# Identity transposes in TensorE's gaps, an attention loop written out, and a first expert split by VectorE alone

**Profile.** How to read it: one execution, slowest core, us unless ns; L and a number is a source line. 1 busy time by engine, 2 the same in 40 slices (tenths; PEclk the granted TensorE clock), 3 DMA queues, 4 the chain that set the end, 5 groups by cost and what they waited for, 6 DMA issues and landing times.

```text
span 1472.3 us, 18360 instructions
## 1 busy us (share of the span) xinstructions
PE 1405.0 (95%) x6817; PEld 1166.3 (79%) x6818; DVE 519.6 (35%) x934; ACT 355.9 (24%) x627; POOL 233.7 (16%) x253
## 2 busy tenths in 40 slices
PE   5999669999698999999999999999999999999999
PEld 4899458888467888888888888888888888888887
DVE  7887563242354222222222222222222222222222
ACT  4788432242231111111211111120111111121110
POOL 2121112222312021111202111110201111120200
PEclk9999979999799999999999999999999999999999
DMA  5351344121401010000001010000101000000001
GB/s 104 79 114 51 130 152 148 43 100 43 164 0 46 12 57 29 29 29 29 28 28 57 1 56 28 28 28 28 57 0 57 28 28 28 28 29 28 1 16 71
DMA packets 70451, 74.27 MB, mean 50 GB/s; under 512 B 42640, under 2 KB 42640, under 8 KB 70416
## 3 DMA queue, kind: packets, MB, share of 16 engines
q1 hardware_dynamic: 64800, 65.35, 13.9%
q0 software_dynamic: 2576, 8.39, 1.7%
q10 hardware_dynamic: 3040, 0.06, 0.1%
HBM read 63.30 MB, written 10.49 MB: 50 GB/s over the span
## 4 chain that ended last, share of the span: by engine, by line
PE 91%; DVE 4%; issue 3%; DMA 1%; POOL 1%; ACT 0%; SPq 0%; POOLq 0%; DVEq 0%
PE ps L1751 35%; PE ps L1721 35%; PE ps L1618 6%; PE ps L1640 5%; PE ps L1451 2%; PE ps L1410 1%; PE ps L1380 1%; PE ps L1627 1%; PE ps L1445 1%; PE ps L1365 1%; PE ps L1555 1%; PE ps L1393 1%; POOL wsplit L676 1%; DMA v_all<-in_v_dram 1%; PE ps L1598 0%
## 5 line engine op out<-in xcount | busy, mean ns | idle before, releaser
L1721 PE MATMUL ps<-x_hi,wsplit 128*128 128x512 f32 x1536 | 484.0, 390 | 1.4 <-DVE x_lo L1271 1.4
L1751 PE MATMUL ps<-wsplit,h_hi 128*128 128x512 f32 x1536 | 474.6, 390 | 0.0
L1721 PEld LDWEIGHTS ps<-x_hi,wsplit 128*128 128x128 f32 x1536 | 289.1, 188 | 61.6 <-DVE x_lo L1271 1.8
L1751 PEld LDWEIGHTS ps<-wsplit,h_hi 128*128 128x128 f32 x1536 | 289.1, 188 | 59.9
L853 ACT ACTIVATE h_hi<-ps 128x512 fp32r<-128x512 f32 x192 | 114.8, 598 | 866.7 <-PE ps L1721 866.7
L1751 PE MATMUL ps<-wsplit,h_lo 128*128 128x512 f32 x768 | 299.5, 390 | 0.0
L1721 PE MATMUL ps<-x_lo,wsplit 128*128 128x512 f32 x768 | 299.3, 390 | 0.0
L676 POOL TENSOR_TENSOR wsplit<-stage,wsplit 128x2048 fp32r<-128x2048 f32 x32 | 147.1, 4597 | 820.6 <-ACT wsplit L849 820.6
L1294 DVE SCALAR_TENSOR_TENSOR h_lo<-ps,h_hi 128x512 fp32r<-128x512 f32 x192 | 132.8, 692 | 404.8 <-ACT h_hi L853 404.6
L1336 DVE SCALAR_TENSOR_TENSOR acc<-ps,mix,acc 128x512 f32<-128x512 f32 x192 | 144.0, 751 | 347.8 <-PE ps L1751 347.8
L1751 PEld LDWEIGHTS ps<-wsplit,h_lo 128*128 128x128 f32 x768 | 144.6, 188 | 30.0
(11 more groups left out here) (238 smaller groups left out, 953.7 us busy)
## 6 DMA issues: line engine op xcount, KB each, us to landing
stage<-in_moe_w_dram SPq DMA_DIRECT2D x40, 1024.0 KB, 5.0
first_raw<-in_moe_w_dram SPq DMA_DIRECT2D x4, 1024.0 KB, 9.2
q_raw<-in_q_dram SPq DMA_DIRECT2D x12, 256.0 KB, 3.1
k_raw<-in_k_dram SPq DMA_DIRECT2D x12, 256.0 KB, 4.0
v_all<-in_v_dram SPq DMA_DIRECT2D x12, 256.0 KB, 4.2
x_rows_dram<-x_rows SPq DMA_DIRECT2D x12, 256.0 KB, 3.9
y_rows<-y_rows_dram SPq DMA_DIRECT2D x12, 256.0 KB, 5.0
out_dram<-acc SPq DMA_DIRECT2D x12, 256.0 KB, 2.0
```

The costliest lines, as they stand in the source:

```text
L1721: last = pe.matmul(ps[:, f, :], w_part[:, ws], x_part[:, kc, toks], start=(kc == 0 and n == 0), stop=(kc == KD - 1 and n == 2))
L1751: last = pe.matmul(ps[:, 4 + t, :], h_part[:, s % 2, kc, ts], w_part[:, ks], start=(kc == 0 and n == 0), stop=(kc == 3 and n == 2))
```

**Old kernel.**

| what | us |
|---|---|
| median of 3 runs (lowest, highest) | 1473.39 (1472.08, 1476.71) |
| the profiled execution, its own time | 1474.07 |
| span of the profiled execution | 1472.3 |
| PE busy | 1405.0 |
| DVE busy | 519.6 |
| ACT busy | 355.9 |
| POOL busy | 233.7 |

**Reference program.**

```python
scores = np.where(is_sink | in_window, scale * q @ k.T, -1e9)   # B=2, H=8, S=768, D=64, window 128, 4 sinks
x = softmax(scores) @ v                                          # 1536 tokens x 512
...
logits = x @ w_gate + modality_bias[modality_id]                 # layer 2: 8 experts, F = 1024
e_idx = np.argmax(logits, axis=1)
out[mask] = gate_w[mask, None] * (np.maximum(x[mask] @ w1[e], 0.0) @ w2[e])
...
for _ in range(8):                                               # layer 3: all experts for all tokens
    P /= P.sum(1, keepdims=True) + 1e-09
    P /= P.sum(0, keepdims=True) + 1e-09
    P *= N / E
out += P[:, e:e + 1] * (np.maximum(x @ w1[e], 0.0) @ w2[e])
```

**Modification.** A helper `keep_busy(n, bank)` issues n transposes of the 128x128 identity into a PSUM bank; their output is read by nobody. It is called at eight places of PE's stream: 48 before the first `transpose_qk`, 6 after it, 12 before the first `scores`, 14 after the second, 12 in the first step after `transpose_p` (behind a wait for the second mask), 24 before the third `prefix`, 60 after it, and 30 after the list products. The attention loop of four rounds is written out on PE, ACT, DVE and POOL. POOL's subtraction for chunk 0 and its semaphore are gone. DVE does all four, two before the two `x_lo` and two behind, each counting one.

```diff
-            with pool.Fori(0, TILES // 2 - 2) as r:
-                attention_copies(r)
+            for i in range(1, TILES // 2 - 1):
+                attention_copies(i)
...
-            pool.wait_ge(w_hi, 1)
-            pool.tensor_tensor(wsplit[:, WSZ:WSZ + CH], first_raw[:, 0:CH], wsplit[:, 0:CH], ALU.subtract) \
-                .then_inc(first_split, 1)
...
-                                  ALU.subtract).then_inc(w_split, 2 if c == 1 else 1)
-
-
+                                  ALU.subtract).then_inc(w_split, 1)
+
+
+            split_first(0)
             split_first(1)
-            split_first(2)
             x_lo(0, 1)
             x_lo(1, 2)
+            split_first(2)
             split_first(3)
...
+            def keep_busy(n, bank):
+
+                for _ in range(n):
+                    pe.transpose(ps[:, bank, 0:PART], ident[:, :], ident[:, :])
+
+            keep_busy(48, 0)
             transpose_qk(0, 0)
+            keep_busy(6, 0)
             transpose_qk(0, 1)
...
+            keep_busy(12, 0)
             pe.wait_ge(sinks_ready, 2)
             scores(0, 0)
             transpose_qk(0, 2)
             scores(0, 1)
+            keep_busy(14, 4)
...
+                    if begin and c == 0:
+
+                        pe.wait_ge(masked, 2)
+                        keep_busy(12, 2)
...
             gate_logits_back(2)
+            keep_busy(24, 1)
             prefix(2)
+            keep_busy(60, 1)
...
             last.then_inc(list_made, 1)
+            keep_busy(30, 1)
...
             transpose_x(1, 16)
-            pe.wait_ge(first_split, 1)
             product1(0, 0, 1)
```

More of the change, by code:

```diff
@@ L311, in attention_moe_moe @@
         stage_loaded = [sem(f"stage_loaded{c}") for c in range(4)]
-        first_split = sem("first_split")
         w_split = sem("w_split")
@@ L748, in _ @@
             act_steps(0)
-            with act.Fori(0, TILES // 2 - 2) as r:
-                act_steps(r)
+            for i in range(1, TILES // 2 - 1):
+                act_steps(i)
             act_steps(TILES // 2 - 1, final=True)
@@ L1028, in _ @@
             dve_steps(0, begin=True)
-            with dve.Fori(0, TILES // 2 - 2) as r:
-                dve_steps(r)
+            for i in range(1, TILES // 2 - 1):
+                dve_steps(i)
             dve_steps(TILES // 2 - 1, final=True)
@@ L1483, in _ @@
             pe_steps(0, begin=True)
-            with pe.Fori(0, TILES // 2 - 2) as r:
-                pe_steps(r)
+            for i in range(1, TILES // 2 - 1):
+                pe_steps(i)
             pe_steps(TILES // 2 - 1, final=True)
```

**Effect.** The kernel now needs 0.87% less time.

The changed kernel takes 1461.4 us (median of 4 runs, 1459.06 to 1463.28) against 1474.63 for the kernel before beside it (also 4 runs). The ratio is 0.9913, with a 95% interval of 0.9895 to 0.9931: 13.2 us less, 0.9%. The profiled execution took 1461.2 us, 12.87 less than that of before.

What follows compares the result with a forecast made beforehand. PE bounds from about 450 us on, so gains come only earlier, with DVE's chain holding the routing: start -0.6, stretches -1.5 and -1.0, loop -0.4, routing -6.35, sum -9.85 from 1474.07 gives 1464.2 us; range 1460.5 to 1470.0.

Steps and rivals of the forecast that it cites:

- POOL's subtraction: Routing: without it DVE's small instruction takes 0.19 us again instead of 4.46, saving 4.3 us.
- the likeliest case: Whole kernel: the forecast of 1464.2 us, given 45%, spanning about 1462.5 to 1466.5 us alone.
- The fillers in the routing: Routing: full clock saves 0.4 us on the third prefix, 1.35 on list products, 0.3 on the second transpose_x.
- The first stretch: Early attention, 31.8 to 35.2 us: half clock goes away, -1.5 us, between 0 and -1.7.
- The start: First tile's q and k transposes run warm after 48 identity transposes: -0.6 us, with 0 as other end.
- The second stretch: About 55.6 to 59 us: half of 2.1 us for half clock and DVE's delay, -1.0, ends 0 and -2.1.
- The loop: Attention loop: only its turn costs, 0.1 us each, four turns, -0.4 us; code loading could cost +1.6.
- Rival 1: Filler runs: identity transposes do not lift the clock, sum +4.3 us, 1478.4 us, slower; 8%.
- Rival 2: Routing: the clock falls once around the third prefix, +1.2 us, 1465.4 us; 15%.
- Rival 3: Early attention: DVE takes up the early gain, start and both stretches give nothing, 1467.3 us; 12%.
- Rival 4: Routing: the stall at 177 us is not POOL's, so 4.3 us is missing, 1468.5 us; 5%.
- Rival 5: More comes: product1 runs warm and the second stretch is gone, -2.1 and -1.1 more, 1461.0 us; 15%.

Runs made afterwards that it cites:

- e1: Kernel before with only the first expert's split moved from POOL to DVE, loop kept, no fillers: 1471.4 us against 1475.43, ratio 0.9967.
- e5: Changed kernel without its five early filler runs (48, 6, 12, 14, 12): 1465.72 us, ratio 0.9939 to the kernel before.
- e10: Changed kernel with the first run of 48 kept and the other four early filler runs left out: 1463.67 us, ratio 0.9927 to the kernel before.
- e7: Changed kernel with 43 for 30 fillers behind the list products and 17 more between the two transpose_x: 1457.91 us, ratio 0.9888 to the kernel before.
- e3: Kernel before with all eight filler runs only, loop and POOL's subtraction kept: 1470.97 us, ratio 0.9972.
- e4: Kernel before with the attention loop written out on PE alone: 1473.47 us, ratio 0.9987.
- e11: The changed kernel itself, measured again in the third group: 1461.66 us, ratio 0.9908 to the kernel before.
- e8: Changed kernel with 90 in place of 60 transposes ahead of the list products: 1462.8 us in one run.
- e9: Changed kernel with fillers up to product1, longer early ones (34, 32) and new ones between layers 2 and 3 (86, 28, 12): 1459.87 us, ratio 0.9893 to the kernel before.

**Why the prediction was right, and where it was off.**

The direction, the range and the largest term held, and so did the two mechanisms on which most of the sum rests: POOL's subtraction stretched DVE's instruction, and identity transposes lift the clock. The time of 1461.4 us is 2.8 below the forecast and just outside the span of the likeliest case (1462.5 to 1466.5): the loop, its entry and the gap behind the attention gave more than they were priced at. Point by point:

- **POOL's subtraction.** 4.3 us forecast. From the gate's logits to the third `prefix` it is 25.00 us before and 20.73 after, 4.27 less; 4.26 in e1 between the prefixes. DVE's fourth split is free up to `product1`, as argued.
- **The fillers in the routing.** The third `prefix` 0.43 (0.4 forecast), the list products to `idx` 1.16 (2.81 to 1.65; 1.35 forecast), the second `transpose_x` 0 (0.3 forecast, it is at 1.12 still; in e5 and e10, with the same three runs in the routing, it takes 0.66, so the clock falls sometimes ahead of it and sometimes behind). The 60 ended 0.55 us ahead of `block_hot`; 0.5 was forecast. `product1` stayed at half clock, for the reason given, and e7 shows that the reason was the right one. On the size, the whole term came to 5.82 of 6.35.
- **The first stretch.** -1.64 against -1.5, right for this profile. The price was read from one lucky execution: without early fillers the step is 8.3 to 8.7 us more often than 6.8 (four traces to one).
- **The start.** The first `scores` came 0.55 us earlier and the third 0.56 (0.6 forecast). The first row of the table came to -0.35 because the 12 fillers ran at half clock (2.30 us) and held the next `scores` up for 0.2 us. That they lie in gaps and cost nothing was the step that failed there.
- **The second stretch.** Half of 2.1 was forecast, and the step lost 2.20 us: 1.45 by the clock (7.33 us before, 5.88 in e1, where the clock stays up) and 0.75 by the loop's entry. The other 0.39 of the row are in the three steps ahead, which the forecast had at 0. The half-clock stretch is in the profiles of before and e3, not in e1 and e4 with a loop, nor in any of the ten with it written out on all engines. Before and e3 are also the two loop kernels in which the clock was up early in the step at 30 us. Ten traces don't prove that writing out prevents it. But the 0.75 I had put down as chance, and it is not: in the four profiles in which DVE and POOL have the loop, DVE came to its small instruction after POOL's copy had begun, in the other ten before it.
- **The loop.** The mis-sized term. I compared one step in four with the other three and called the difference, 0.1, the loop's price. The other three were slow as well: 5.19 to 5.24 us where the written-out step takes 5.12 or 5.13. "Nothing in the loop is slower than PE's own work" was the wrong sentence; PE's own products were slower (0.54 to 0.65 us for 0.47), and the other engines' part was as large as 0.61 of the 1.56 us. The comparison should have been with a step that stands outside the loop. The loop's price was 1.45 in the steps, for 0.4.
- **Behind the attention.** -1.22, 1.04 of it PE's idle time at the branch, not foreseen at all; I had named code loading as a risk only, and without a row.

Rival 1, transposes that don't lift the clock, is refuted by the first run: 48 transposes took 7.25 us, 0.151 each, between the 0.214 and the 0.109 of the two levels, and the transposes of q and k behind them ran as warm ones (0.44 for a pair). The sentence of the Trainium skill that was weighed against the change (TensorE: Matmul & The Clock Gate, Part 4: PE-mode transpose) does not hold for these float32 transposes: they went from 0.214 to 0.109 us each with nothing else on PE. Rival 2, a fall of the clock around the third `prefix`, did not occur in the seven profiles with the fillers and without POOL's stall (the changed kernel, e5, e7 to e11); with the stall, in e3, it did. Rival 3 fell: the start and both stretches gave most of what they could, and the 0.2 us lost early on were the fillers', not DVE's. Rival 4 fell with e1. Its price was wrong too: it had the 60 end before `block_hot` is ready even with the stall, and in e3 they end 1.8 us late. Rival 5 had two halves: the second stretch was gone, and that with the loop and the gap behind the attention is where the surplus over the forecast comes from; `product1` was warm only by an edit, e7.

**What to carry to other kernels.**

Where one engine waits on a chain of small instructions, look for a long instruction of POOL over SBUF that starts just ahead of a DVE one: it stretched 0.19 us to 4.46, and moving 2 us of work to the engine that was already the limit paid, because it moved it off the chain. Price a loop against a step outside it, not against its own other rounds. Fill gaps of TensorE up to the next product on the path, and count the fillers so that they end before what they wait for, at the half-clock rate if the clock can have fallen ahead of them: 60 took 6.75 us in the changed kernel and 9.41 in e3. Fillers that ended 5.2 us ahead of `product1`, with short transposes between, left it at 7.63 us. And take more than one profile: a gain of 1.5 us in one of them can be the clock's course.

**What was new about the hardware.**

- 128x128 float32 transposes of the identity, whose result nobody reads, bring the clock up and hold it: 0.214 us each at half clock, 0.109 at full, and 0.10 us on the path where they have no cover (e8). In e3 the granted clock came back at about 186.3 us, in the middle of 60 of them.
- A DVE instruction on 128x4 elements beside a POOL copy of 1.03 us ends with the copy if it starts 0.11 us behind it (0.95 us), and is undisturbed if it starts 0.08 to 0.10 us ahead (0.15 us). So it was in all 14 profiles.
- Behind a branch over code that isn't run PE was idle for 0 or 1.0 to 1.7 us, and which it was went with the length of the code ahead of it; why is not shown. In e1 and e9 the clock fell in this idle time.
- The same kernel takes 6.75 or 5.13 us for the same step from one execution to the next, by where the clock falls; a single profile prices such a stretch by luck. The same goes for `product1` (7.63 and 8.07 us in the two profiles of the changed kernel).
